# Query, key and gate operands laid out twice by the host, and the first two heads' splitting shared by three engines

### What does this kernel compute?

```python
batch, n_heads, seq, head_dim = (4, 8, 1152, 64)
q_pool = q.reshape(B, H, S // 2, 2, D).mean(axis=3)
scores = scale * np.matmul(q_pool, k.transpose(0, 1, 3, 2))
attn = softmax(scores)
x = np.matmul(attn, v)                      # 576 rows of 64, per batch and head
logits = x_rows @ w_gate;  local = sigmoid(x_rows @ w_local)
# per token: expert e (the last one is kept where local >= 0.5)
out = p[e] * (np.maximum(x @ w1[e], 0.0) @ w2[e])   # 8 experts, 512 -> 1024 -> 512
```

### Which lines change?

The host lays `q_t`, `k_t` and `gates` out twice, over 128 rows, and each load is one DMA over 128 partitions. For pair 0 the work is spread anew. VectorE splits the queries of side 0 and does `rest_k` of side 0. ScalarE does `round_k` of both sides, as a Copy into `kstack`, at the head of its stream. GpSimd splits the queries of side 1 and does `rest_k` of side 1. The semaphores `first_q` and `first_k` become one per side. `WARM_UP` goes from 24 to 34. All later pairs are split as before.

```diff
-WARM_UP = 24
+WARM_UP = 34
...
         def load_q(p, side):
-            for half in range(2):
-                sp.dma_start(qraw[half * DH:(half + 1) * DH, side].rearrange("p f t -> p (f t)"),
-                             q_t[p, side]).then_inc(q_loaded[side], 16)
+            sp.dma_start(qraw[:, side].rearrange("p f t -> p (f t)"), q_t[p, side]).then_inc(q_loaded[side], 16)
 
         def load_k(p, side):
-            for half in range(2):
-                sp.dma_start(kraw[half * DH:(half + 1) * DH, side], k_t[p, side]).then_inc(k_loaded[side], 16)
+            sp.dma_start(kraw[:, side], k_t[p, side]).then_inc(k_loaded[side], 16)
...
-        for half in range(2):
-            sp.dma_start(gates_raw[half * DH:(half + 1) * DH], gates).then_inc(gates_loaded, 16)
+        sp.dma_start(gates_raw[:], gates).then_inc(gates_loaded, 16)
         load_v(0)
         for side in range(2):
-            sp.wait_ge(first_q, side + 1)
+            sp.wait_ge(first_q[side], 1)
             load_q(1, side)
-            sp.wait_ge(first_k, side + 1)
+            sp.wait_ge(first_k[side], 1)
             load_k(1, side)
...
@@ GpSimd
-        for side in range(2):
-            split_q(0, side).then_inc(first_q, 1)
+        split_q(0, 1).then_inc(first_q[1], 1)
+        pool.wait_ge(first_q[1], 1)
+        pool.wait_ge(first_k_round[1], 1)
+        rest_k(nc.gpsimd, 0, 1).then_inc(first_k[1], 1)
+        pool.wait_ge(first_k[1], 1)
...
@@ TensorE, score(f, 0) of pair 0
-                    pe.wait_ge(first_q, side + 1)
-                    pe.wait_ge(first_k, side + 1)
+                    pe.wait_ge(first_q[side], 1)
+                    pe.wait_ge(first_k[side], 1)
...
@@ ScalarE, ahead of the phases
+        for side in range(2):
+            act.wait_ge(k_loaded[side], 16)
+            nc.scalar.activation(kstack[0][:, side], kraw[:, side], ACT.Copy).then_inc(first_k_round[side], 1)
...
@@ VectorE, ahead of the phases
-        for side in range(2):
-            dve.wait_ge(k_loaded[side], 32)
-            round_k(nc.vector, 0, side).then_inc(first_k_step, 1)
-            dve.wait_ge(first_k_step, side + 1)
-            rest_k(nc.vector, 0, side).then_inc(first_k, 1)
+        dve.wait_ge(q_loaded[0], 16)
+        add_q(nc.vector, 0).then_inc(first_q_step, 1)
+        dve.wait_ge(first_q_step, 1)
+        scale_q(nc.vector, 0, 0).then_inc(first_q_step, 1)
+        dve.wait_ge(first_q_step, 2)
+        rest_q(nc.vector, 0, 0).then_inc(first_q[0], 1)
+        dve.wait_ge(first_k_round[0], 1)
+        rest_k(nc.vector, 0, 0).then_inc(first_k[0], 1)
...
@@ the host's layout
-    return q_t, k_t, v_t, gates
+    q_t, k_t = (_np.concatenate([a, a], axis=2) for a in (q_t, k_t))
+    return q_t, k_t, v_t, _np.concatenate([gates, gates], axis=0)
```

More of the change, by code:

```diff
@@ L191, in attention @@
     q_step, k_step = sem("q_step"), sem("k_step")
-    first_q, first_k, first_k_step = sem("first_q"), sem("first_k"), sem("first_k_step")
+    first_q, first_k = [sem("first_q0"), sem("first_q1")], [sem("first_k0"), sem("first_k1")]
+    first_q_step, first_k_round = sem("first_q_step"), [sem("first_k_round0"), sem("first_k_round1")]
     q_split, k_split = sem("q_split"), sem("k_split")
@@ L392, in add_q @@
     def add_q(unit, side):
-        unit.tensor_tensor(qsum[:, side, 0], qraw[:, side, 0], qraw[:, side, 1], ALU.add).then_inc(q_step, 1)
+        return unit.tensor_tensor(qsum[:, side, 0], qraw[:, side, 0], qraw[:, side, 1], ALU.add)
     def scale_q(unit, buf, side):
         unit.tensor_scalar(qsum[:, side, 1], qsum[:, side, 0], SCORE_SCALE, 1.0, ALU.mult, ALU.mult)
-        unit.tensor_scalar(qstack[buf][:, 0, q_cols(side)], qsum[:, side, 0], SCORE_SCALE, 1.0, ALU.mult, ALU.mult).then_inc(q_step, 1)
+        return unit.tensor_scalar(qstack[buf][:, 0, q_cols(side)], qsum[:, side, 0], SCORE_SCALE, 1.0, ALU.mult, ALU.mult)
     def rest_q(unit, buf, side):
@@ L412, in split_q @@
         def split_q(p, side):
-            n = 2 * p + side
-            pool.wait_ge(q_loaded[side], 32 * (p + 1))
-            add_q(nc.gpsimd, side)
+            n = 2 * p + side - 1
+            pool.wait_ge(q_loaded[side], 16 * (p + 1))
+            add_q(nc.gpsimd, side).then_inc(q_step, 1)
             pool.wait_ge(q_step, 2 * n + 1)
-            scale_q(nc.gpsimd, p % 2, side)
+            scale_q(nc.gpsimd, p % 2, side).then_inc(q_step, 1)
             pool.wait_ge(q_step, 2 * n + 2)
@@ L451, in split @@
             split_q(p, side).then_inc(q_split, 1)
-            pool.wait_ge(k_loaded[side], 32 * (p + 1))
+            pool.wait_ge(k_loaded[side], 16 * (p + 1))
             round_k(nc.gpsimd, p % 2, side).then_inc(k_step, 1)
@@ L753, in projection_gates @@
         def projection_gates():
-            dve.wait_ge(gates_loaded, 32)
+            dve.wait_ge(gates_loaded, 16)
             for half in range(2):
```

### What does the profiler show before the change?

How to read it: one execution, slowest core, us unless ns; L and a number is a source line. 1 busy time by engine, 2 the same in 40 slices (tenths; PEclk the granted TensorE clock), 3 DMA queues, 4 the chain that set the end, 5 groups by cost and what they waited for, 6 DMA issues and landing times. The chain is left out here.

```text
span 863.3 us, 14404 instructions
## 1 busy us (share of the span) xinstructions
PE 835.5 (97%) x5390; PEld 535.7 (62%) x5391; DVE 468.2 (54%) x668; ACT 398.2 (46%) x570; POOL 336.1 (39%) x326
## 2 busy tenths in 40 slices
PE   5899999999999999999999998999999999999995
PEld 4687787887887878878788774543333333333331
DVE  4577577675676766867867554632232332422322
ACT  1566565665655655655656551233223223232230
POOL 6663573473374365366357401021122122221211
PEclk7899999999999999999999998999999999999999
DMA  9623524534433467344762105667615374001100
GB/s 216 169 62 98 145 62 104 139 72 115 118 104 97 108 70 153 97 104 103 195 160 97 36 9 185 243 223 247 232 40 171 111 264 164 24 32 31 36 24 18
DMA packets 55368, 100.93 MB, mean 117 GB/s; under 512 B 28629, under 2 KB 28629, under 8 KB 55320
## 3 DMA queue, kind: packets, MB, share of 16 engines
q1 hardware_dynamic: 51752, 90.03, 38.7%
q0 software_dynamic: 3568, 10.23, 3.7%
HBM read 90.78 MB, written 9.99 MB: 117 GB/s over the span
## 5 line engine op out<-in xcount | busy, mean ns | idle before, releaser
L840 DVE TENSOR_REDUCE negmax<-psum 128x1 f32<-128x1152 f32 x144 | 195.4, 1358 | 100.6 <-PE psum L518 79.1
L658 ACT ACTIVATE probs<-psum,negmax 128x1152 f32<-128x1152 f32 x128 | 156.7, 1224 | 71.8 <-DVE negmax L840 67.6
L518 PE MATMUL psum<-kstack,qstack 128*128 128x384 f32 x768 | 171.0, 359 | 9.2 <-DVE kstack L407 5.7
L543 PE MATMUL psum<-ident,probs 128*128 128x128 f32 x1152 | 160.2, 275 | 3.2 <-ACT probs L658 2.8
L543 PEld LDWEIGHTS psum<-ident,probs 128*128 128x128 f32 x1152 | 134.0, 142 | 15.6 <-issue 6.2
L518 PEld LDWEIGHTS psum<-kstack,qstack 128*128 128x128 f32 x768 | 132.2, 194 | 16.8 <-ACT probs L658 10.9
L1316 PE MATMUL psum<-wbuf,shared 128*64 x288 | 129.0, 601 | 3.8 <-DVE second L1508 3.8
L1318 PE MATMUL psum<-second,shared 128*64 128x512 f32 x288 | 129.0, 601 | 0.0
L1297 PE MATMUL psum<-wbuf,xgT 128*64 x288 | 127.4, 595 | 0.3 <-issue 0.3
L1299 PE MATMUL psum<-second,xgT 128*64 128x512 f32 x288 | 127.4, 595 | 0.0
L653 ACT ACTIVATE pT<-psum 128x512 f32<-128x512 f32 x160 | 95.3, 595 | 68.5 <-PE psum L543 66.8
(11 more groups left out here) (239 smaller groups left out, 980.3 us busy)
## 6 DMA issues: line engine op xcount, KB each, us to landing
wbuf<-in_w SPq DMA_DIRECT2D x64, 512.0 KB, 4.6
qraw<-in_q_t SPq DMA_DIRECT2D x64, 288.0 KB, 5.0
kraw<-in_k_t SPq DMA_DIRECT2D x64, 288.0 KB, 6.0
vraw<-in_v_t SPq DMA_DIRECT2D x16, 576.0 KB, 5.6
x_rows<-x_out SPq DMA_DIRECT2D x32, 128.0 KB
second<-in_w SPq DMA_DIRECT2D x8, 512.0 KB, 7.9
x_rows<-x_out SPq DMA_DIRECT2D x32, 16.0 KB
e_rows<-early_rows SPq DMA_DIRECT2D x4, 72.0 KB, 5.6
```

The costliest lines, as they stand in the source:

```text
L518: last = nc.tensor.matmul(dst[:, third, 0:THIRD], qstack[p % 2][:, part, tile_cols(side, i)], kstack[p % 2][:, side, third * THIRD:(third ...
L543: last = nc.tensor.transpose(dst[:, i * P:(i + 1) * P], probs[side][:, i, c * P:(c + 1) * P], ident[:])
L658: nc.scalar.activation(probs[side][:, i, :].rearrange("p (a b) -> p a b", a=3), slot(f, i)[:, :, 0:THIRD], ACT.Exp, bias=negmax[:, p % 2, ...
L840: nc.vector.tensor_reduce(negmax[:, p % 2, col:col + 1], slot(f, i)[:, :, 0:THIRD], AX.XY, ALU.max, negate=True).then_inc(max_ready, 1)
```

### How fast was the old version?

| | us |
|---|---|
| Median of 3 executions | 866.05 |
| Lowest, highest | 865.8, 866.7 |
| The profiled execution's own time | 865.11 |
| Its span in the trace | 863.3 |
| TensorE busy | 835.5 (97%) |
| VectorE, ScalarE, GpSimd busy | 468.2, 398.2, 336.1 |

### What was expected?

TensorE's stream was taken as the bound from about 30 us on, leaving the start to win: 3.0 + 2.85 + 1.05 = 6.9 us, so 865.1 - 6.9 = 858.2, plus 0.9 to the median: 859.0, range 856.5 to 862.8.

### Faster or slower?

The kernel now needs 0.97% less time.

The changed kernel took 858.21 us in the median of 4 executions (857.5 to 858.52), against 866.38 for the kernel before (865.8 to 867.84, 4 executions with the new one beside them): a ratio of 0.9903, 95% interval 0.9889 to 0.9917. The forecast was 859.0, with a range of 856.5 to 862.8. Between the two profiled executions the difference is 6.6 us: 865.1 against 858.5, spans of 863.3 and 856.7. The sum of the prediction was 6.9.

The account below looks back on a forecast made before the run.

Parts of the forecast that it names:

- What bounds the kernel: From about 30 us on TensorE's own stream sets the pace, so an earlier start should reach the end whole.
- The loads: Pair 0's loads over 128 partitions run at 366 GB/s, 1.6 us each, landing at 5.0, 6.6, 8.2 and 9.8.
- Rival 1: Loads at the start stay at 226 GB/s; gain only 3.4 us, total 862.6; chance 0.12.
- Head 0: Splitting of the first queries and keys ends at 9.1 us; first score at 9.2 instead of 12.20, gaining 3.0 us.
- The rule on the shared ports: VectorE and GpSimd lock each other out for whole instructions; it decides which goes first around 7.8 us.
- Rival 2: GpSimd's add of queries 1 goes before VectorE's `rest_k`; 1.3 us less gain, total 860.3; chance 0.10.
- From the first score to the transposes: From 9.2 to 19.0 us; gains 2.85 us up to the first maximum and 1.05 from tiles 2 and 3.
- The clock behind: After TensorE's idle 16.15 to 19.0 us, the low clock lasts as before: 0, bounds 1.7 us less or more.
- Rival 3: No clock fall at 19 us; total 857.3; chance 0.10.
- The moved work: ScalarE's second Copy (9.85 to 11.0) costs nothing; GpSimd's side 1 chain ends at 16.1, before its use at 19.5.
- Rival 5: Side 1's keys on GpSimd become the last wait at the start; slower, total 868; chance 0.03.
- The sum: First transposes of probabilities move from 25.9 to 19.0 us, 6.9 us gained; 858.2 profiled, 859.0 against a median of 866.05.

Follow-up runs that it names:

- splitting-only kernel: The changed kernel with its loads put back to two halves of 64 partitions each; 866.17 us, ratio 0.9976 to the kernel before.
- loads-only kernel: The kernel before with only the host's double layout and one DMA per load, old splitting and 24 warm-up transposes; 862.4 us, ratio 0.9934.
- filled kernel: The changed kernel with 14, 21 and 22 idle transposes in the start's two gaps and at the attention's end, 40 warm-up transposes; 854.18 us, ratio 0.9838.
- first filled kernels: The changed kernel with 8 and 13 idle transposes in the start's gaps, 856.25 us; the same plus 12 at the attention's end, 855.03 us.

### Why was the prediction right, point by point?

**What bounds the kernel.** Shown: TensorE's stream carries the head start from 24 us to the end, and the kernel with half loads for pairs 1 to 15 had a median 0.5 us from that of the one with whole loads (858.02 and 858.54), well within their spreads. The loads of the later pairs are worth nothing in the median, as stated from the earlier trace rows.

**The loads.** Right in kind and, as far as the runs tell, in cause; a little low in size: about 400 GB/s, 1.5 us a load, where 366 GB/s and 1.6 us were taken from windows that held other work too. The first add started at 4.46 instead of 5.05 and ScalarE at 5.83 instead of 6.65. Only 0.1 us a load of this is the rate; the rest is the 3.4 us ahead of the first load, which the prediction carried over from the halves. In the nine other profiles with whole loads for pair 0 the first add started between 4.48 and 4.82, so part of the 4.46 is chance. Rival 1 (226 GB/s) is out for this kernel. The splitting-only kernel has its loads at that rate, and there its arithmetic held: transposes at 22.38, where it said 22 to 23.

**Head 0.** VectorE's query chain took 2.42 us (4.46 to 6.88) for a predicted 2.6, the Copy on ScalarE 1.16 for 1.14, the subtraction 1.35 for 1.22. That price was read from the end of a GpSimd instruction, and it is the price of a subtraction that has waited: in the loads-only kernel VectorE's subtraction again ended 1.20 us behind the GpSimd instruction that held it up (8.58 and 7.38). Alone it takes 1.35, as in the splitting-only kernel (1.36, with GpSimd idle). The first score started at 8.53 for 9.2: 0.8 us from the earlier landing of keys 0, less 0.13 for the subtraction.

**The rule on the shared ports.** What decided was the order: VectorE's subtraction began at 7.03, before queries 1 landed, and kept its 1.35 us; GpSimd's add, issued at 7.71 within it, took 1.96 instead of 1.40. Rival 2 is out. In the loads-only kernel the two engines' instructions alternate, three of GpSimd's four wait for one of VectorE's, and its chain is stretched by 1.9 us. The rule of the Trainium skill (SBUF — State Buffer, "Who interferes with whom"), by which whoever comes second waits for the whole instruction, describes both kernels. So the changed assignment does more than divide the work: for head 0 it keeps the two engines apart.

**From the first score to the transposes.** Predicted 9.8 us, measured 10.4 (8.53 to 18.95), and this is the step that failed. From score to first maximum it was 1.34 us for 1.4, and the kernel with keys 1 back on VectorE confirms the removed wait at 1.8 us; the rest of the 2.9 is tile 0 at the full clock and loads that no longer hold VectorE up. But tiles 2 and 3 were to run at the full clock, a term of 1.05 us, of which 0.4 came: between 10.9 and 12.6 us TensorE idles for 1.75 us, which the prediction had in its times and left out of its account of the clock. The clock fell at about 14, and tiles 2 and 3 took 3.52 us together where the prediction had 2.8 (13.35 to 16.15). This and the earlier first score (0.7 us) cancelled: tile 3 ended at 16.15, as predicted, and 19.0 was met by 18.95. That agreement is luck. The kernels with idle transposes show that the term was there to be had: in the last of them the clock stays up and tiles 2 and 3 are through by 15.4, although its first score starts 0.2 us later.

**The clock behind.** The term was taken as 0, with a low stretch of twice the length as a bound. That 0 was too good: the low clock lasted 5.1 us of work after the idle stretch instead of 3.35, and the head start shrank from 6.97 to 6.14 us by the third tile of phase 1. The 0.4 us that came back near 490 us hid half of this. Rival 3 (no fall) is out for this kernel; the filled kernel makes it true and shows what it is worth.

**The moved work.** GpSimd's chain for side 1 ended at 15.4, before the predicted 16.1 and over 4 us ahead of its use at 19.7. Rival 5 is out. ScalarE's second Copy ended at 10.3, before the first exponential at 11.3.

**The sum.** 6.9 us predicted and 6.6 between the profiled executions: 0.8 us lost to the longer low clock, and 0.5 regained later without a known reason. The addition itself is 0.1 off (858.2 and 0.9 are 859.1). The medians differ by 8.2 (and 7.5 where both ran again). That extra is not in the sum. The times of the kernel before scatter by 2 to 6.5 us in the four groups, those of the changed kernel by 1.0 and 2.7, and the profiled execution of before, at 865.1, was faster than all four that were timed beside the changed kernel. The stall near 325 us is one source of scatter that was seen in the profiles of three other kernels; its releaser is outside the profile, no execution of the kernel before was profiled with it, and what causes it stays open.

### What carries over to other kernels?

Where a load fills only half the partitions, look whether it can fill all of them: the queues moved 226 GB/s into 64 partitions and 400 into 128, at the same busy share, and a change of layout on the host gave it. At a start in which engines hand over to each other, walk every engine's stream up to the first point where the bound engine runs free, and count every gap of TensorE on the way: here the clock fell behind one of 1.75 us, and it stayed low for 5.1 us of full work after the next one. Transposes that produce nothing are a cheap filler for such gaps, when their count is fitted to the gap at the full clock's price (here 0.12 us each).

### What did the hardware show that I had not expected?

The profile's clock column reads 1.00 from the start of the span, but the idle transposes tell another story. The windows of their line alone in the changed kernel:

```profile
1.60:6.60 5.00, 5.00 (x24) 5.00 (x25) 1.00 0.95 358
7.20:8.10 0.90, 0.90 (x9) 0.73 (x7) 1.00 0.97 381
```

They pass at 0.21 us each up to 6.6 us and at 0.1 to 0.13 from 7.2 on. The clock was low at the start and rose at about 7 us, and the column shows the full level until the first change that was recorded. It doesn't rise at the same moment in every execution, though the transposes start at 1.53 us in all of them. Two windows of the same line in the kernel with 24 of them:

```profile
1.60:4.20 2.60, 2.60 (x13) 2.60 (x14) 1.00 0.91 307
4.40:5.90 1.50, 1.31 (x12) 1.07 (x10) 1.00 1.01 399
```

There the rise is at about 4.3 us. The 0.205 us per transpose of the earlier trace rows was thus nearly the price at 1.2 GHz, and the counts of the first filled kernels were made for it: 8 and 13, where 14 and 21 filled the gaps.

Two more: a load whose pattern has an outer dimension of 2 ran, by its share of 0.13, on two of the sixteen DMA engines, at 52 GB/s. And in the splitting-only kernel ScalarE and VectorE stood still together (4.16 and 7.65 us idle), with no releaser that the profile names, while the DMA queues were full of small transfers; that the one comes from the other is not shown.
